# First MLP in half-row matmuls: gate on partitions 0-63, value on 64-127

### What is the reference?

```python
# x (2, 4096, 192), 8 heads of 24, 7 taps: causal mix with a softmax over the taps
w = softmax(weight_gen, axis=-1)                    # per token, head, tap
mixed[s] = sum_k w[s, :, k] * x_pad[s + k]          # 8192 tokens x 192
# first MLP, d_ff = 1536
g = sigmoid(mixed @ w_gate) * (mixed @ w_val)
y = g @ w_out1                                      # 8192 x 192
# second MLP, d_ff = 2048
h = y @ w_in
out = (h * cos(h)) @ w_out2
```

### What was edited?

The 192 channels are cut into three blocks of 64 rows. The weights lie as `[64 gate rows; 64 value rows]` for each block, and the activations, xT, have block 0 and 1 on the two halves of the partitions (part 0 high, part 1 low) and block 2 as part 2 (high on 0-63, low on 64-127). A second copy, xS, has the halves exchanged; two DMAs write it. Gate uses partitions 0-63 and value 64-127, each in nine matmuls of 64 rows, issued in turn into different PSUM banks. Down does the same with the two halves of the hidden rows, into four banks, of which two pairs are added afterwards: ScalarE copies banks 1 and 3, VectorE adds banks 0 and 2. This addition and the split of the output move into steps 2, 4 and 5 of the next tile. The transposes become 16 of half the rows in place of 8. Down runs three steps behind up, and the tile is transposed after step 8. A part of the mixing runs two tiles ahead. For tile 0 the tap weights and the sum of the mixing lie in PSUM. The weights are split by 128 columns at a time, and ScalarE takes the high parts that GpSimd made.

```diff
-LAG1, LAG2 = 2, 5
-TPOS = 9
+LAG1, LAG2 = 3, 5
+TPOS = 8
...
+            def swap_halves(t, parity):
+                sp.wait_ge(tx_split, t * 4 + 4)
+                for to, of in ((slice(0, DB), slice(DB, P)), (slice(DB, P), slice(0, DB))):
+                    sp.dma_start(xS[to, parity, :, :].bitcast(F32),
+                                 xT[of, parity, :, :].bitcast(F32)).then_inc(swap_in[parity], 16)
...
-            def split_w1(c):
-                act.wait_ge(w1_in[c], 7 * 16)
-                for q in range(4):
-                    nc.scalar.activation(w1h[:, c, q, :], w1_raw(c, q), ACT.Copy).then_inc(w1_hi, 1)
+            def split_w1_hi(f):
+                c, cols = f // CH, slice(f % CH * P, (f % CH + 1) * P)
+                if f % CH == 0:
+                    act.wait_ge(w1_in[c], 3 * 16)
+                nc.scalar.activation(w1h[:, c, :, cols], w1_raw(c)[:, :, cols], ACT.Copy).then_inc(w1_hi, 1)
...
+            def output1_sum(t):
+
+                dve.wait_ge(y1_copied, t * 2 + 1)
+                nc.vector.scalar_tensor_tensor(y_a[:, :], acc[:, 0, :], INV_2PI, y_a[:, :], op0=ALU.mult,
+                                               op1=ALU.add).then_inc(acc_free, 2)
+                dve.wait_ge(y1_copied, t * 2 + 2)
+                nc.vector.scalar_tensor_tensor(y_b[:, :], acc[:, 2, :], INV_2PI, y_b[:, :], op0=ALU.mult,
+                                               op1=ALU.add).then_inc(acc_free, 2)
...
+            def first_product(dst, k):
+                nc.vector.tensor_tensor(heads(dst), heads(xs[:, 0, k:k + TJ, :]), tap_weights(k, prob_first),
+                                        ALU.mult).then_inc(att, 1)
+
+            def first_add(dst, src):
+                nc.vector.tensor_tensor(dst, mixed_first, src, ALU.add).then_inc(att, 1)
...
+            gate_passes = ((xT, 0, w1h, 0), (xT, 0, w1l, 0), (xT, 1, w1h, 0), (xT, 2, w1h, 2), (xT, 2, w1l, 2),
+                           (xS, 0, w1h, 1), (xS, 0, w1l, 1), (xS, 1, w1h, 1), (xS, 2, w1h, 2))
+            val_passes = ((xT, 0, w1h, 1), (xT, 0, w1l, 1), (xT, 1, w1h, 1), (xT, 2, w1h, 2), (xS, 2, w1h, 2),
+                          (xS, 0, w1h, 0), (xS, 0, w1l, 0), (xS, 1, w1h, 0), (xS, 2, w1l, 2))
+            XT_PASSES = 4
+
+            def up_half(rows, bank, u, f, passes, n):
+                c, cols = f // CH, slice(f % CH * P, (f % CH + 1) * P)
+                x_part, part, w, k = passes[n]
+                return nc.tensor.matmul(up[:, bank, :], w[rows, c, k, cols], x_part[rows, u, part, :],
+                                        start=n == 0, stop=n == len(passes) - 1)
+
+            def down_half(rows, bank, lhs, g, start, stop):
+                return nc.tensor.matmul(acc[:, bank, :], lhs[rows, :], g[rows, :], start=start, stop=stop)
...
-                nc.tensor.matmul(a, a_hi, gh[:, r, :], start=start, stop=False)
-                nc.tensor.matmul(a, a_lo, gh[:, r, :], start=False, stop=False)
-                nc.tensor.matmul(a, a_hi, gl[:, r, :], start=False, stop=stop)
-                nc.tensor.matmul(b, b_both, gh[:, r, :], start=start, stop=False)
-                nc.tensor.matmul(b, b_both, gl[:, r, :], start=False, stop=stop).then_inc(down_done, 1)
+                down_half(top, 0, a_hi, h, start, False)
+                down_half(bottom, 1, a_hi, h, start, False)
+                down_half(top, 0, a_lo, h, False, False)
+                down_half(bottom, 1, a_lo, h, False, False)
+                down_half(top, 0, a_hi, l, False, stop)
+                down_half(bottom, 1, a_hi, l, False, stop)
+                if f == 0:
+                    pe.wait_ge(acc_free, t * 4 + 4)
+                down_half(top, 2, b_both, h, start, False)
+                down_half(bottom, 3, b_both, h, start, False)
+                down_half(top, 2, b_both, l, False, stop)
+                down_half(bottom, 3, b_both, l, False, stop).then_inc(down_done, 1)
...
+            def transpose_half(rows, bank, q, j):
+                dims = slice(0, P) if q == 0 else slice(P, D)
+                cols = slice((q * TJ + j) * DB, (q * TJ + j + 1) * DB)
+                return nc.tensor.transpose(up[0:dims.stop - dims.start, bank, cols], mixed[rows, j, dims],
+                                           ident[rows, rows])
...
-                project_up(up[:, b, :], u, w1h, w1l, 0, f).then_inc(gate_up, 1)
-                project_up(up[:, b + 1, :], u, w1h, w1l, 2, f).then_inc(val_up, 1)
+                for n in range(len(gate_passes)):
+                    if f == 0 and n == XT_PASSES:
+                        pe.wait_ge(swap_in[u], (t - u) * 16 + 32)
+                    if f == TPOS and not last and n == len(gate_passes) - 1:
+                        pe.wait_ge(prod_done, k)
+                        pe.wait_ge(att, (t + 2) * ATT_OPS)
+                    gate = up_half(top, b, u, f, gate_passes, n)
+                    val = up_half(bottom, b + 1, u, f, val_passes, n)
+                gate.then_inc(gate_up, 1)
+                val.then_inc(val_up, 1)
```

More of the change, by code:

```diff
@@ L33 @@
 WOC = CH * D
[L34 to L37, removed]
+KS = 3
+SLOT = KS * CW + WOC
+ATT_OPS = 17
+WARM_AT = 10
 WARM_UP = (14, 6)
@@ L198, in load_w1 @@
                 cols = slice(c * CW, (c + 1) * CW)
[L199 to L203, removed]
+                for n, w in enumerate((w_gate, w_val)):
+                    sp.dma_start(w1_raw(c)[n * DB:(n + 1) * DB, :, :],
+                                 w.rearrange("(k p) n -> p k n", k=KS)[:, :, cols]).then_inc(w1_in[c], 16)
                 sp.dma_start(wo1_raw(c), wo1_v[:, c * CH:(c + 1) * CH, :]).then_inc(w1_in[c], 16)
@@ L229, in _ @@
             load_x(2, 0)
[L230 to L233, removed]
             def turn(t, parity):
@@ L238, in turn @@
                 load_x(t + 3, parity)
+                swap_halves(t + 1, parity)
                 store_y1(t)
-            with sp.Fori(0, PAIRS - 2) as i:
+            turn(0, 1)
+            sp.wait_ge(w1_lo, F1)
+            sp.wait_ge(wo1_lo, 2 * F1 // CH)
+            for c in range(F2 // CH):
+                load_w2(c)
+            turn(1, 0)
+            with sp.Fori(1, PAIRS - 2) as i:
                 turn(i * 2, 1)
@@ L304, in _ @@
             nc.gpsimd.tensor_tensor(shared[0], shared[0], shared[1], ALU.add).then_inc(shared_taps, 1)
[L306 to L316, removed]
+            for c in range(F1 // CH):
+                for f in range(c * CH, (c + 1) * CH):
+                    split_w1_lo(f)
+                split_wo1_lo(c)
             for c in range(F2 // CH):
                 for q in range(2):
-                    pool.wait_ge(w2_in[c], 3 * 16)
-                    pool.wait_ge(val_up, (W2_FIRST_TILE + 2 * c + q) * F1 + TPOS + 2)
-                    nc.gpsimd.tensor_copy(w2h[:, c, q, :], w2_raw(c, q)).then_inc(w2_hi, 1)
                     pool.wait_ge(w2_hi, 2 * c + q + 1)
@@ L335, in _, with split_wo1_hi, split_w2_hi @@
         def _(act):
[L336 to L339 removed]
+            def split_w1_hi(f):
[3 more added lines that the diff above has]
+                nc.scalar.activation(w1h[:, c, :, cols], w1_raw(c)[:, :, cols], ACT.Copy).then_inc(w1_hi, 1)
+            def split_wo1_hi(c):
                 fs = slice(c * CH, (c + 1) * CH)
[L341 to L343 removed]
+                nc.scalar.activation(wo1[:, fs, 0:D], wo1_raw(c), ACT.Copy).then_inc(wo1_hi, 1)
+            def split_w2_hi(c, q):
+                act.wait_ge(w2_in[c], 3 * 16)
+                nc.scalar.activation(w2h[:, c, q, :], w2_raw(c, q), ACT.Copy).then_inc(w2_hi, 1)
             def split_wo2(c):
@@ L359, in output1_hi, with transposed_hi @@
-            def output1_hi(t, u):
-                act.wait_ge(y_stored, t * 16 + 16)
[L362 to L366, removed]
+            def transposed_hi(tau, parity, bank):
+                act.wait_ge(tx_done, tau + 1)
+                for h in range(2):
+                    turned = up[:, bank + h, :].rearrange("p (q j n) -> p q j n", q=2, j=TJ)
+                    halves = xT[:, parity, :, :].rearrange("p q (j h n) -> p q j h n", j=TJ, h=2)[:, :, :, h, :]
+                    nc.scalar.activation(halves[:, 0], turned[:, 0], ACT.Copy).then_inc(tx_hi, 1)
+                    nc.scalar.activation(halves[0:DB, 2], turned[0:DB, 1], ACT.Copy).then_inc(tx_hi, 1)
@@ new lines, in output1_copy, with output1_hi_a @@
+            def output1_copy(t):
+                act.wait_ge(down_done, (t + 1) * F1)
+                nc.scalar.activation(y_a[:, :], acc[:, 1, :], ACT.Copy, scale=INV_2PI).then_inc(y1_copied, 1)
+                nc.scalar.activation(y_b[:, :], acc[:, 3, :], ACT.Copy, scale=INV_2PI).then_inc(y1_copied, 1)
+            def output1_hi_a(t):
+                act.wait_ge(y_stored, t * 16 + 16)
+                act.wait_ge(acc_free, t * 4 + 6)
+                nc.scalar.activation(y1T[:, 0, :], y_a[:, :], ACT.Copy).then_inc(y1_hi, 1)
+                act.wait_ge(acc_free, t * 4 + 8)
```

(178 more changed lines are left out.)

140 lines of the change are left out of this document (72 added, 68 removed).

### Where does the old version spend its time?

How to read it: one execution, slowest core, us unless ns; L and a number is a source line. 1 busy time by engine, 2 the same in 40 slices (tenths; PEclk the granted TensorE clock), 3 DMA queues, 4 the chain that set the end, 5 groups by cost and what they waited for, 6 DMA issues and landing times.

```text
span 1296.9 us, 19226 instructions
## 1 busy us (share of the span) xinstructions
PE 1266.2 (98%) x6376; PEld 1096.1 (85%) x6376; DVE 891.3 (69%) x1337; ACT 725.1 (56%) x1323; POOL 393.9 (30%) x309
## 2 busy tenths in 40 slices
PE   3999999999999999999999999999999999999998
PEld 3788888888888888888887999999999999999998
DVE  8887787778877787778854565556655556655554
ACT  2354344434444344434446777777776777777776
POOL 6600000000000000000003555555555555555555
PEclk9999999999999999999999999999999999999999
DMA  8311110101011110100211010101101000011100
GB/s 235 108 58 37 48 46 33 55 30 55 24 55 36 49 44 35 55 30 24 74 50 49 26 37 12 36 36 36 36 26 35 36 31 17 36 36 36 36 1 25
DMA packets 16502, 57.30 MB, mean 44 GB/s; under 512 B 1636, under 2 KB 5346, under 8 KB 16352
## 3 DMA queue, kind: packets, MB, share of 16 engines
q1 hardware_dynamic: 16480, 57.01, 12.9%
HBM read 38.13 MB, written 18.87 MB: 44 GB/s over the span
## 4 chain that ended last, share of the span: by engine, by line
PE 93%; DVE 4%; issue 1%; ACT 1%; DMA 1%; SPq 0%; DVEq 0%; ACTq 0%
PE up L698 54%; PE acc L737 14%; PE acc L736 7%; PE acc L715 3%; PE acc L714 3%; PE acc L713 3%; PE acc L716 3%; PE acc L717 3%; PE acc L733 1%; DVE mixed L499 1%; DVE tap_b L495 1%; DVE gl L576 1%; PE up L744 1%; DVE hid L567 1%; DVE tap_a L495 1%
## 5 line engine op out<-in xcount | busy, mean ns | idle before, releaser
L330 POOL TENSOR_TENSOR gl<-hid,gh 128x512 fp32r<-128x512 f32 x256 | 329.2, 1287 | 258.7 <-ACT gh L426 258.7
L698 PE MATMUL up<-xT,w1h 128*128 128x512 f32 x1152 | 386.3, 389 | 0.0
L602 DVE SCALAR_TENSOR_TENSOR hid<-up,turns 128x512 f32<-128x512 f32 x256 | 177.0, 692 | 238.6 <-ACT turns L415 233.4
L698 PE MATMUL up<-xT,w1l 128*128 128x512 f32 x768 | 299.0, 389 | 0.0
L392 ACT ACTIVATE gh<-hid 128x512 fp32r<-128x512 f32 x192 | 121.5, 633 | 255.0 <-DVE hid L567 255.0
L698 PE MATMUL up<-xT,w2h 128*128 128x512 f32 x768 | 260.3, 393 | 2.4 <-DVE hid L609 2.4
L698 PEld LDWEIGHTS up<-xT,w1h 128*128 128x128 f32 x1152 | 216.4, 188 | 45.3
L415 ACT ACTIVATE turns<-up 128x512 int32<-128x512 f32 x256 | 154.2, 602 | 155.7 <-PE up L698 155.7
L567 DVE TENSOR_TENSOR hid<-hid,up 128x512 f32<-128x512 f32 x192 | 131.9, 687 | 101.4 <-PE up L698 100.2
L698 PE MATMUL up<-xT,w2l 128*128 128x512 f32 x512 | 201.2, 393 | 0.0
L386 ACT ACTIVATE hid<-up 128x512 f32<-128x512 f32 x192 | 114.3, 595 | 118.6 <-PE up L698 117.8
(11 more groups left out here) (82 smaller groups left out, 1592.5 us busy)
## 6 DMA issues: line engine op xcount, KB each, us to landing
xs<-in_x_dram SPq DMA_DIRECT2D x14, 960.0 KB
first_mlp_out<-outs SPq DMA_DIRECT2D x16, 768.0 KB, 3.3
xT<-first_mlp_out SPq DMA_DIRECT2D x16, 768.0 KB, 4.3
out_dram<-outs SPq DMA_DIRECT2D x16, 384.0 KB, 2.3
raw<-in_moe_w_out_dram SPq DMA_DIRECT2D x1, 1536.0 KB, 8.8
tapw<-in_weight_gen_dram SPq DMA_DIRECT2D x1, 1456.0 KB, 11.1
raw<-in_moe_w_out_dram SPq DMA_DIRECT2D x3, 384.0 KB, 8.2
raw<-in_moe_w_in_dram SPq DMA_DIRECT2D x4, 256.0 KB, 4.4
```

Source lines behind the costliest of these rows:

```text
L330: nc.gpsimd.tensor_tensor(gl[:, r, :], hid[:, r, :], gh[:, r, :], ALU.subtract).then_inc(lo2, 1)
L602: nc.vector.scalar_tensor_tensor(hid[:, r, :], up[:, f % 4, :], QUARTER, turns[:, f % 2, :], op0=ALU.add, op1=ALU.subtract).then_inc(frac_ ...
L698: ins = nc.tensor.matmul(dst, w, xT[:, parity, part, :], start=n == 0, stop=n == len(passes) - 1)
```

### What were the times without the change?

| | before |
|---|---|
| runs, us | 1299.19, 1296.7, 1297.36 |
| median, us | 1297.36 |
| the profiled execution's own time, us | 1298.69 |
| its span in the profile, us | 1296.9 |
| granted clock, share of full speed | 0.996 |
| PE busy, us | 1266.2 (98%) |
| PEld (weight loads) busy, us | 1096.1 (85%) |
| DVE busy, us | 891.3 (69%) |
| ACT busy, us | 725.1 (56%) |
| POOL busy, us | 393.9 (30%) |
| share of PE in the chain that ended last | 93% |

### What was expected?

The prediction took TensorE to bound the first MLP: from 1297 us, 40 less for steps, 6 more for transposes, 2 more for waits and 4 less at the start gave 1261 us, range 1242 to 1292 us.

### Faster or slower?

Run time went down by 3.2%.

The changed kernel takes 1255.31 us (1253.93 to 1258.62, four runs) against 1297.2 us before: a ratio of 0.9677, with a 95% interval of 0.966 to 0.9695. That is faster by 42 us, against a forecast of 1261 us. The profiled execution took 1258.62 us, with a span of 1256.3 us and a granted clock of 0.995.

A forecast was written before the change was run, and what follows sets the result against it.

The forecast's parts named there:

- main term: First MLP steps: 14 pairs of half-row matmuls at 228 ns replace 15 whole ones, 0.21 us less a step, 40 us over 192.
- the transposes: Transposes of each tile: 16 halves for 8 whole ones, 1.3 against 0.9 us a tile, 6 us in all given back.
- the waits: First MLP: VectorE's extra work of about 1.5 us a tile still fits under a tile; 2 us charged for scattered waits.
- The way to slower: First MLP: a pair costs 250 ns by issue or load, step 3.50 us, time 1318 us; slower by over 0.2% 0.14.
- reading of the page: First MLP: PE at 9 tenths in every slice after the first, VectorE at 7 to 8 tenths and off the path.
- the half swap: Start of tile 0: the swap by DMA ahead of the fifth pass takes back 3 us of the earlier start.
- The start: Tile 0's mixing: products in PSUM near 1.1 us, not 2.18, some 7 us earlier; 4 us won after the swap.
- The sum: Whole kernel: 1297 - 40 + 6 + 2 - 4 = 1261 us, with the second MLP unchanged.

### Why was the prediction right in its main term, and wrong on the transposes and the waits?

**The main cause: one matmul slot fewer in each step.** The forecast said that TensorE bounds the first MLP, that two half-row matmuls side by side cost what one whole one costs, taken as 228 ns, and that 14 pairs in place of 15 matmuls save 40 us over 192 steps. This held. Where the slot comes from can be counted: 192 channels times three products (high x high, high x low, low x high) are 576 rows, or 4.5 matmuls of 128 rows. Gate and value took five each, of which one half added only a low x low product. With 64 rows it is nine halves each, nine pairs where there were ten matmuls. Pairs start every 227 ns, a step fell from 3.40 to 3.18 us, and 192 slots of 0.227 us are 43.5 us. With a tenth pair put into the up projection, so that a step has 15 slots again, the step went back to 3.40 us and the kernel to 1294.6 us, so that 39 of the 42 us that the change had won were gone.

**Loads and issue did not bind.** The way to slower was that two loads and two matmuls would not fit into 227 ns, for which the forecast took two loads in line, 0.22 us. The trace after has both loads of a pair in one row of 0.19 us, the length of one whole load, and the pairs keep their pace. (The forecast's sum for this case, 1318 us, left out its own 2 us for waits. And its reading of the page was a little too even: PE is at 8 tenths in the last slice, and VectorE at 5 and 4 in the last two slices of the first MLP. Neither touches the forecast time.)

**The transposes: the sign was wrong.** The forecast charged 6 us for 16 half transposes in place of 8 whole ones, at one load after another. They run in pairs like the matmuls, and each streams 64 columns where a whole one streams 128: 16 take 0.44 us (301.78 to 302.22 us in the trace after), 8 whole ones took 0.79 us (150.56 to 151.35 before). A tile in the steady part takes 38.65 us after and 41.71 before, 3.06 less, of which 12 slots are 2.72 us; the other 0.34 us, 5 us over 16 tiles, are a gain where a loss was charged.

**The waits: the size was wrong.** The forecast charged 2 us for scattered waits of VectorE and 3 us for the half swap. Between the first matmul and the transposes of tile 3 the kernel before lost 4 us and the changed one 21 us. TensorE stands idle 4.3 us for the swap by DMA and then runs at 0.50 of its clock to 34 us, about 2 us more. Then VectorE paces tile 0, so that the slots saved there are lost again as waits: it mixes all of tile 1 in steps that are now 3.18 us long, and where GpSimd splits weights beside it one subtraction takes 1.50 in place of 0.69 us, so that steps take 3.88 us (47.81, 51.69 and 55.57 us); another 2.6 us pass before the transposes of tile 1. Tile 1 adds 1.3 and 2.2 us where the exponentials of all other tiles keep ScalarE and VectorE, and tile 2 waits 1.6 us for its swap. With those of 0.3 to 0.4 us in tile 0 these waits come to 13 us. TensorE's clock fell back to half twice more behind them, from 61.5 to 65.0 and from 88.8 to 92.3 us, some 1.6 us each, which with the first such stretch makes 5 us of low clock; the other 3 us were not split up. That a share of busy time fits under a tile says little where the steps of one tile carry more than the others. With the first three steps of tile 0 reading only the half that needs no swap, and so not waiting for it, the kernel took 1252.7 us, some 3 us less, because 3.9 us behind a product of VectorE came in place of the wait; the intervals overlap, so the size stays open.

**The start.** The forecast had the first matmul 7 us earlier, by products of 1.1 us in place of 2.18, a figure for which it named no row. They took 0.95 us, and it came 7.75 us earlier. With the tap weights and the sum of tile 0's mixing put back into SBUF the same product took 2.30 us, the first matmul came 7.7 us later and the kernel took 8.5 us more, 1264.3 us (5.7 us between the two profiled spans).

**The sum** came out only 6 us too high, and that is luck in good part: 12 us too little for waits stand against 11 us too much for the transposes. The terms as measured: -43.5 for the slots (forecast -40), -5 for the transposes (+6), -8 for the start (-7) and +17 for waits and low clock (+5, with the 3 us for the swap) are -39.5 us (forecast -36), and the profiled spans differ by 40.6 us.

**What the forecast did not ask** is why the down projection, which has five slots either way, was changed at all. With down in five whole matmuls again and up in half-row pairs the kernel took 1332 us, slower than before the change. Each border between half-row and whole matmuls costs at least 0.20 us: 0.09 us until the next start and 0.11 us because the first weight load behind it does not run ahead. Two borders a step are 0.40 us, nearly twice the slot that is saved, and the step took 3.63 us, where the kernel before takes 3.40 and the changed one 3.18. Half rows in up and down alike are what makes the gain possible. The Trainium skill, TensorEngine Tiling (Array Packing), under Key Properties, states that a change of the tiling mode drains TensorE; that trace agrees in so far as every such change costs time, 0.20 us a border.

### What carries over to other kernels?

Count TensorE's work in slots of row groups: where contractions of 64 rows leave half of the array idle, two independent outputs in the two halves fill it, and the price of a pair was here that of one matmul, 0.227 us for 512 columns. Keep the matmuls between them in the same row mode (the transposes were halved too; whole ones between half rows were not tried), and issue the two halves in turn: with the nine matmuls of one half ahead of the nine of the other the kernel took 1363 us, 108 us more, in a single run. And when steps get shorter, look at the tiles that carry extra work on other engines, not at the mean.

### What did the runs show of the hardware that was not expected?

- Two weight loads of 64 rows into different halves stand in one row of 0.19 us, the length of one load of 128 rows.
- Half-row matmuls do not start in the order of issue: with gate's nine issued ahead of value's nine, value's first started at 304.92 us and gate's seventh at 305.14 us. The Trainium skill, TensorE: Matmul & The Clock Gate, in its Part 3 on row and column tiling, says that matmuls start and end strictly in program order; this trace differs, and the measurement decides.
- A border between whole and half-row matmuls of 512 columns costs 0.20 us in either direction: the next start comes after 0.32 us and the one behind it after 0.34, in place of 0.23 each.
- A product of VectorE that reads the tap weights from PSUM took 0.95 us beside a busy GpSimd. With the weights and the sum of the mixing in SBUF it took 2.30 us, and GpSimd's two products at that time 4.53 in place of 3.04 us: both engines gained.
